# Attention, routed experts and a dense layer: the slots' rows leave the experts' sorted order

### What does this kernel compute?

```python
# attention, per batch b (8) and head h (8): x is 512 x 64, state is 32 x 64 (32 slots)
a      = softmax(scale * x @ state.T);  xread = a @ state      # 512 rows
a2     = softmax(scale * state @ x.T);  sread = a2 @ x         # 32 rows, the slots
x = concat([xread, sread], rows)        # per batch 512 + 32 rows of 512: 4352 rows
# experts
logits = x @ w_gate;  e = argmax(logits)                       # one of 8 experts per row
y = softmax(logits)[e] * sigmoid(x @ w_output_gate)[e] * (relu(x @ w1[e]) @ w2[e])
# dense layer
h = y @ w_in                                                   # 512 -> 2048
g = 0 if h <= -1, h if h >= 1, else (h + 1)**2 / 4
out = g @ w_out                                                # 2048 -> 512
```

### Which lines change?

The dense stage's last block is now made of the 256 slot rows alone; the first eight blocks read the 4096 x rows in the experts' order. For this the ranks put the slots behind all x rows of their expert, and `sorted_info` and the gaps of `sorted_y` are counted over x rows only. Each tile's output is stored a second time, in tile order, to a new buffer `tile_y`, whose part beyond the last sure tile is filled with zeros during attention. The places of the slot rows in `tile_y` are worked out by VectorE in a chain of small operations (`places_of_slots`), an indirect DMA fetches them, and since they come in the order of `out`, their results go out as two plain DMAs, one from ScalarE's and one from SyncE's queue, in place of two indirect ones.

```diff
+    tile_y = nc.dram_tensor("tile_y", [TILES * P, DM], F32, kind="Internal").ap()
-    sorted_info = nc.dram_tensor("sorted_info", [ROWS, 2], F32, kind="Internal").ap()
+    sorted_info = nc.dram_tensor("sorted_info", [XT * P, 2], F32, kind="Internal").ap()
...
+        def store_slots(engine, a):
+
+            engine.dma_start(out.rearrange("(b r) d -> b r d", r=S + NS)[a * (P // NS):(a + 1) * (P // NS), S:S + NS, :],
+                             orow[a][:, :]).then_inc(slots_stored, 16)
...
             for b in range(2, B):                                   # SyncE
                 load_x_next(b, b % 2)
+                if b == 3:
+                    sp.dma_start(tile_y[TT * P:TILES * P, :].rearrange("(t p) d -> p t d", p=P),
+                                 zero[:, :].unsqueeze(1).to_broadcast([P, TILES - TT, DM])).then_inc(tails_zeroed, 16)
...
-            sp.wait_ge(y_stored, 16 * (BIG + E + 2))
+            sp.wait_ge(y_stored, 32 * (BIG + E + 2 + ST))
...
-            sp.wait_ge(y_stored, 16 * tail + 48)
+            sp.wait_ge(y_stored, 32 * tail + 96)
...
-            for j in range(TT - 2, TT):
-                sp.wait_ge(yt_made, j - 1)
-                load_y(j, j % 2)
+            sp.wait_ge(out_copied[1], copied_before(BLOCKS - 1) + 1)
+            store_slots(sp, 1)
...
             scatter(B - 2, 0)                                       # GpSimd
+            scatter(B - 1, 1, last=True)
             pool.wait_ge(slot_rows_copied, 1)
-            pool.wait_ge(slots_found, B)
+            pool.wait_ge(slots_found, B + 1)
             for t in range(ST):
                 pool.indirect_dma_start(out=slot_x[:, :],
...
-            scatter(B - 1, 1, last=True)
...
+            pool.wait_ge(slots_placed, 1)
             pool.sem_inc(scatter_go, 1)
...
+            pool.tensor_copy(info_of[:, XT:TT, :], info[:, XT:TT, :]).then_inc(slot_weights_known, 1)
...
-            for i in range(BLOCKS):
-                for a in range(BIG if i < BLOCKS - 1 else 2):
+            for i in range(BLOCKS - 1):
+                if i == BLOCKS - 3:
+                    pool.wait_ge(load_go, 1)
+                    for t in range(ST):
+                        pool.wait_ge(yt_made, XT + t - 1)
+                        pool.indirect_dma_start(out=yrow[t][:, :], out_offset=None, in_=tile_y[:, :],
+                                                in_offset=bass.IndirectOffsetOnAxis(ap=slot_place[:, t:t + 1], axis=0)
+                                                ).then_inc(slots_loaded[t], 16)
+                for a in range(BIG):
...
             def y_out(t, first_two=False):                          # ScalarE
                 act.wait_ge(down_done, t + 2)
                 if not first_two or t:
-                    act.wait_ge(y_stored, 16 * t)
+                    act.wait_ge(y_stored, 32 * t)
                 nc.scalar.copy(ytile[:, :], pB[:, 0:NB]).then_inc(y_copied, 1)
...
                 act.dma_start(sorted_y[bass.ds(row, P), :], ytile[:, :]).then_inc(y_stored, 16)
+                act.dma_start(tile_y[bass.ds(t * P, P), :], ytile[:, :]).then_inc(y_stored, 16)
...
+            act.wait_ge(tails_zeroed, 16)
             act.wait_ge(half_up, 1)
...
             out_copy(BLOCKS - 1, 0, last_sum=True)
+            act.wait_ge(out_copied[0], copied_before(BLOCKS - 1) + 1)
+            store_slots(act, 0)
...
+            def places_of_slots():                                  # VectorE
+                hit, picks, place, back = onehot[0][:, 0:ST, :], picked[:, 0:ST, :], best[:, 0:ST], best[:, ST:2 * ST]
+                rank = record[:, XT:TT, 2 * E + 1]
+
+                def of_slots(v, to):
+                    link(nc.vector.tensor_tensor(picks, hit, by_e(v, ST), ALU.mult))
+                    link(nc.vector.tensor_reduce(to, picks, AX.X, ALU.add))
+
+                link(nc.vector.tensor_scalar(cnt[2][:, :], cnt[0][:, :], float(P), -float(P), ALU.mult, ALU.add))
+                of_slots(cnt[2], back)
+                link(nc.vector.tensor_tensor(cnt[4][:, :], a[:, :], cnt[0][:, :], ALU.subtract))
+                link(nc.vector.tensor_tensor(back, rank, back, ALU.is_ge))
+                link(nc.vector.tensor_scalar(cnt[4][:, :], cnt[4][:, :], again[:, 0:1], float(P), ALU.add, ALU.mult))
+                of_slots(cnt[4], place)
+                link(nc.vector.tensor_tensor(place, place, rank, ALU.add))
+                of_slots(cnt[6], col[1][:, 0:ST])
+                link(nc.vector.tensor_tensor(back, back, col[1][:, 0:ST], ALU.mult))
+                nc.vector.tensor_tensor(slot_place[:, :], place, back, ALU.add).then_inc(slots_placed, 1)
...
             first_h_lo(1, hs)
+            places_of_slots()
             turn_x(3)
...
             pe.wait_ge(tally_done, B)                               # TensorE
-            rank_rows(SLOT_RANKS, 0, ST, 1).then_inc(ranks_made, 1)
             pe.wait_ge(onehot_done, B + 1)
+            rank_rows(LAST_RANKS, 1, CH, 1).then_inc(ranks_made, 1)
+            for c in range(CH):
+                nc.tensor.matmul(SLOT_RANKS, ones[:, :], onehot[1][:, c:c + 1, :].to_broadcast([P, ST, E]),
+                                 start=(c == 0), stop=False)
+            rank_rows(SLOT_RANKS, 0, ST, 1, begun=True)
             pe.wait_ge(tally_done, B + 2)
-            rank_rows(LAST_RANKS, 1, CH, 0)
+            nc.tensor.matmul(COUNTS_OF_X, ones[:, :], tally[1][:, :], start=True, stop=False)
+            for c in range(CH):
+                nc.tensor.matmul(COUNTS_OF_X, ones[:, :], onehot[1][:, c, :], start=False, stop=(c == CH - 1))
             nc.tensor.matmul(LAST_COUNTS, ones[:, :], tally[2][:, :], start=True, stop=True).then_inc(ranks_made, 1)
```

More of the change, by code:

```diff
@@ L104, in build @@
         info_of = sb(ctx, "info_of", [P, TT, 2])
-        out_row = sb(ctx, "out_row", [P, TT], I32)
+        out_row = sb(ctx, "out_row", [P, XT], I32)
+        slot_place = sb(ctx, "slot_place", [P, ST], I32)
         early = ExitStack()
@@ L261, in build @@
         out_rows_known = sem("out_rows_known")
+        slot_weights_known = sem("slot_weights_known")
+        tails_zeroed = sem("tails_zeroed")
+        slots_placed = sem("slots_placed")
+        slots_loaded = [sem(f"slots_loaded{i}") for i in range(ST)]
+        slots_stored = sem("slots_stored")
         store_go = sem("store_go")
@@ L310, in build @@
         SLOT_RANKS = bank(1)[:, 0:ST * E]
-        LAST_COUNTS = bank(0)[:, CH * E:CH * E + E]
+        LAST_COUNTS = bank(1)[:, ST * E:(ST + 1) * E]
+        COUNTS_OF_X = bank(1)[:, (ST + 1) * E:(ST + 2) * E]
         FIRST_COUNT = bank(0)[:, 0:2]
@@ L416, in _ @@
                 sp.wait_ge(scattered[par], 16 * CH * (B // 2 - 1 - par))
+            sp.wait_ge(tails_zeroed, 16)
             for t in range(2):
@@ L433, in load_y @@
                 sp.dma_start(yrow[k][:, :], sorted_y[bass.ds(j * P, P), :]).then_inc(y_loaded[k], 16)
-            sp.wait_ge(info_scattered, 16 * TT)
-            sp.dma_start(info_of[:, :, :], sorted_info.rearrange("(t p) c -> p t c", p=P)).then_inc(info_loaded, 16)
-            sp.wait_ge(y_stored, 16 * (BIG + E + 2))
+            sp.wait_ge(info_scattered, 16 * XT)
+            sp.dma_start(info_of[:, 0:XT, :], sorted_info.rearrange("(t p) c -> p t c", p=P)).then_inc(info_loaded, 16)
+            sp.wait_ge(y_stored, 32 * (BIG + E + 2 + ST))
             for j in range(2):
@@ L453, in _ @@
                     load_y(first_row(i) + a, a % 2)
-            for j in range(TT - 2, TT):
-                sp.wait_ge(yt_made, j - 1)
-                load_y(j, j % 2)
+            sp.wait_ge(out_copied[1], copied_before(BLOCKS - 1) + 1)
+            store_slots(sp, 1)
             for a in range(BIG):
-                sp.wait_ge(out_stored[a], 16 * (BLOCKS if a < 2 else BLOCKS - 1))
+                sp.wait_ge(out_stored[a], 16 * (BLOCKS - 1))
+            sp.wait_ge(slots_stored, 16 * ST)
         @block.gpsimd
@@ L511, in scatter @@
             def scatter(b, par, last=False):
-                pool.wait_ge(slots_found, b + 2 if last else b + 1)
+                pool.wait_ge(slots_found, b + 1)
                 if not last:
@@ L564, in _ @@
             pool.wait_ge(rows_placed, 1)
+            pool.wait_ge(slots_placed, 1)
             pool.sem_inc(scatter_go, 1)
             def scatter_info(e):
-                for t in range((e - 1) * 5, min(e * 5, TT)):
+                for t in range((e - 1) * 5, min(e * 5, XT)):
                     pool.indirect_dma_start(out=sorted_info[:, :],
@@ L615, in _ @@
             pool.wait_ge(info_loaded, 16)
-            pool.tensor_copy(out_row[:, :], info_of[:, :, 1]).then_inc(out_rows_known, 1)
+            pool.tensor_copy(out_row[:, :], info_of[:, 0:XT, 1]).then_inc(out_rows_known, 1)
             pool.wait_ge(out_rows_known, 1)
-            for i in range(BLOCKS):
-                for a in range(BIG if i < BLOCKS - 1 else 2):
+            pool.wait_ge(slot_weights_known, 1)
+            for i in range(BLOCKS - 1):
```

(24 more changed lines are left out.)

### What did one profiled run look like?

One profiled execution on the slowest core, in us unless ns is written; L12 is line 12 of the kernel. 1 busy time (PEld: TensorE's weight loads), 2 busy tenths in 40 slices (PEclk: granted clock), 3 DMA queues, 4 the chain that ended last, 5 costly groups with the idle time before them and its releaser, 6 DMA issues.

```text
span 1331.5 us, 20311 instructions
## 1 busy us (share of the span) xinstructions
PE 1305.4 (98%) x6374; PEld 1088.9 (82%) x6375; DVE 955.6 (72%) x2022; ACT 410.5 (31%) x640; POOL 387.2 (29%) x213
## 2 busy tenths in 40 slices
PE   8999999999999999999999999999999999999996
PEld 6888888888888888888888888888888888888885
DVE  3666878999888989967677576675775757756342
ACT  3455332223333322422222222222222222222232
POOL 2377581966690839370010100100001001010010
PEclk9999999999999999999999999999999999999998
DMA  6656543445552535520010100100100001010000
GB/s 152 161 159 174 175 125 101 141 143 131 153 142 79 147 105 176 166 95 17 16 40 16 40 17 16 39 16 16 40 16 32 16 16 39 16 40 1 0 32 16
DMA packets 97774, 100.58 MB, mean 76 GB/s; under 512 B 48704, under 2 KB 68160, under 8 KB 97216
## 3 DMA queue, kind: packets, MB, share of 16 engines
q1 hardware_dynamic: 61792, 61.95, 17.2%
q10 hardware_dynamic: 29408, 20.20, 5.6%
q0 software_dynamic: 6528, 17.87, 3.5%
HBM read 69.80 MB, written 30.18 MB: 75 GB/s over the span
## 4 chain that ended last, share of the span: by engine, by line
PE 93%; DVE 2%; ACT 1%; issue 1%; DMA 1%; SPq 1%; another core or an unknown queue 0%; POOL 0%; POOLq 0%; DVEq 0%; ACTq 0%
PE area L1747 27%; PE area L1761 27%; PE area L1696 16%; PE area L1651 16%; PE area L1470 2%; PE area L1440 1%; PE area L1460 1%; DMA xin<-in_x 1%; PE area L1427 1%; PE area L1487 1%; SPq L360 1%; PE area L1494 0%; DVE rowsum L1036 0%; DVE yrow L1299 0%
## 5 line engine op out<-in xcount | busy, mean ns | idle before, releaser
L1761 PE MATMUL area<-W,gs 128*128 128x512 f32 x1632 | 394.0, 389 | 1.7 <-DVE gs L1344 1.7
L1747 PE MATMUL area<-ys,W 128*128 128x512 f32 (+1 forms) x1728 | 394.3, 377 | 0.0
L1747 PEld LDWEIGHTS area<-ys,W 128*128 128x128 f32 x1728 | 313.4, 188 | 61.1
L1761 PEld LDWEIGHTS area<-W,gs 128*128 128x128 f32 x1632 | 305.2, 188 | 65.2 <-DVE gs L1344 2.6
L1252 DVE STREAM_TRANSPOSE area<-hrow 32x256 f32<-32x256 f32 x576 | 262.6, 456 | 41.4 <-ACT hrow L741 32.1
L623 POOL DMA_INDIRECT out<-orow,out_row x34 | 32.8, 964 | 694.9 <-ACT orow L830 606.2
L814 ACT ACTIVATE gate<-gate,half_col 128x512 f32<-128x512 f32 (+1 forms) x144 | 100.7, 700 | 379.3 <-DVE gate L1338 378.2
L1696 PE MATMUL area<-W,hs 128*128 x888 | 210.6, 393 | 0.0
L1338 DVE TENSOR_SCALAR gate<-area 128x512 f32<-128x512 f32 (+1 forms) x144 | 95.3, 662 | 156.7 <-PE area L1747 156.6
L1651 PE MATMUL area<-W,xs 128*128 x864 | 201.9, 389 | 0.0
L1696 PEld LDWEIGHTS area<-W,hs 128*128 128x128 f32 x888 | 164.9, 188 | 40.4 <-issue 7.5
(11 more groups left out here) (199 smaller groups left out, 807.0 us busy)
## 6 DMA issues: line engine op xcount, KB each, us to landing
stage<-in_moe_w SPq DMA_DIRECT2D x64, 256.0 KB
stage<-in_moe_w SPq DMA_DIRECT2D x16, 1024.0 KB
sorted_y<-ytile ACTq DMA_DIRECT2D x38, 256.0 KB
xtile<-slot_x ACTq DMA_DIRECT2D x144, 64.0 KB
yrow<-sorted_y SPq DMA_DIRECT2D x34, 256.0 KB, 2.7
xin<-in_x SPq DMA_DIRECT2D x60, 128.0 KB, 3.1
stage<-in_moe_w_in SPq DMA_DIRECT2D x4, 1024.0 KB
stage<-in_moe_w_out SPq DMA_DIRECT2D x4, 1024.0 KB
```

What stands on the lines that cost most here:

```text
L1747: last = nc.tensor.matmul(HIDDEN[n % 2][:, 0:width], wq[:, wp, :], ys[par][:, yp, k, 0:width], start=(k == 0 and wp == HI and yp == HI), s ...
L1761: last = nc.tensor.matmul(SUMS[a], gs[n % 2][:, gp, a * P:(a + 1) * P], W[:, q // 2 + 2, wp, at:at + DM], start=(n == 0 and gp == HI and w ...
```

### How long did it take before?

| | |
|---|---|
| median of three runs | 1328.63 us |
| the profiled execution, its own time | 1333.59 us |
| its span | 1331.5 us |
| TensorE (PE) busy | 1305.4 us, 98% |
| VectorE (DVE) busy | 955.6 us, 72% |
| ScalarE (ACT) busy | 410.5 us, 31% |
| GpSimd (POOL) busy | 387.2 us, 29% |
| chain that ended last | PE 93%, DVE 2%, ACT 1%, issue 1%, DMA 1% |
| moved by DMA | 100.58 MB, mean 76 GB/s |
| mean granted TensorE clock | 0.995 of full speed (2.4 GHz) |

### What was predicted before the run?

The prediction took TensorE, busy for 98% of the span, to bound the kernel, so only edges could move; -1.2 - 0.3 + 0.3 + 0.5 + 0.5 = -0.2 us gave 1328.4 us, range 1325.5 to 1333.

### Did it help?

About level: a run takes 0.2% less time than it did.

The changed kernel takes 1326.05 us, the median of 20 runs (1325.10 to 1327.80); the kernel before took 1328.58 us beside it (20 runs, 1327.52 to 1330.12). The ratio is 0.998, with a 95% interval of 0.9973 to 0.9987: 2.5 us less, or 0.19%.

What follows compares the result with a forecast made beforehand.

Steps and rivals of the forecast that it cites:

- The term for the end: End of the program: plain store lands about 1323.4, second indirect one about 1324.6; 1.2 us less, up to 2 us.
- up to 0.8 us more: Program's end: possible further gain if GpSimd's queue also holds the end up; 0.3 us of it counted in the sum.
- the doubled stores: Experts' stage: every tile's output is stored twice and the next tile's copy waits for both; +0.5 us likely.
- the zeroing: Attention: zeroing tail tiles puts 2.9 MB on the queue bringing x for the fifth batch; 0 to 1 us, summed as +0.5.
- the extra rank matmuls: Before the first expert's layer: about a dozen more tiny matmuls at some 0.03 us each, +0.3 us.
- The thirteen operations for the slots' places: VectorE: a dozen small operations fall into a stretch where it idles 5 us, costing nothing.
- the same copy's wait before the change: Output copy released at 195.37, 10.7 us after its store's issue at 184.65; a second 256 KB makes it 1 to 2 us later.
- the feared way to 1335 us: Seven later experts: doubled stores outlast a tile's period, 1 us of TensorE each, about 1335 us; slower overall had chance 0.23.

### Why was the prediction right, and which of its terms were not?

The forecast was 1328.4 us, no change that shows, in a range of 1325.5 to 1333 us. The measured 1326.05 us lies in the range, near its fast edge. It was right that TensorE's work is untouched and that only the edges can move. Its central value was 2.4 us too slow, and its reading of the end had the wrong mechanism. That the number came out so near is in part luck: at the end two errors of 5 and 6 us stood against each other.

**The main cause of the gain: GpSimd no longer has the last word.** When GpSimd's last instruction comes late, the program's span ends 8.5 to 8.7 us after it. This held in seven kernels, whether the instruction was an indirect store of 256 KB, an indirect DMA of 1 KB, or a copy of 0.21 us. That copy, put behind the last output copy of a kernel whose results go out by plain stores, took it from 1321.54 to 1326.81 us; moving it 3.4 us earlier made the end 3.4 us earlier. In the kernel before, GpSimd's second indirect store ended its issue at 1322.82 us and the span at 1331.5 us; its data had stopped moving at about 1324.1 us. With the plain stores GpSimd is done 37 us before the last matmuls. The plain stores alone, put into the kernel before (where they put 256 rows in the wrong places), gave 1326.46 us, a ratio of 0.9981 against 0.998 of the whole change; the indirect stores alone, put back into the changed kernel, gave 1329.69 us, and the gain was gone.

**The term for the end was mis-sized, twice over.** I had the end follow the landing of the last store, at 2.7 us for either kind, and so priced the change at the 1.2 us by which GpSimd's second issue waits for its first. The stretch from the last matmuls to the end went from 13.3 to 10.9 us, 2.4 us. Behind that number are two errors of opposite sign. GpSimd's two indirect stores were worth 7.3 us: with each last tile as four plain stores of 32 rows instead, the stretch is 6.0 us. Of these, some 1.2 us are the wait of the second issue that I had priced, and some 6 us GpSimd's late end. The "up to 0.8 us more" that I allowed for GpSimd's queue was the right place and an eighth of the size. And the plain stores of the change do not land in 2.7 us but in some 7, at a DMA share of 0.25, which leaves 4.9 of the 7.3 us unearned. The cause is the outermost dimension of their target: it is 4, the batches. The 2.7 us came from a load whose outermost dimension is the 128 partitions; equal bytes were not enough to make it comparable. The change thus kept about a third of what it could have had: with each store as four of 32 rows the kernel took 1321.54 us, with the eight of them shared between two queues 1320.69 us, and with the slots' rows in an order that makes the outermost dimension 16, 1320.84 us.

**What should have been seen before the run.** In the trace of before the span ended 9.6 us after the start of the last issue, and I had 2.7 us of it explained. The other 6.9 us I took for a constant of every program. Nothing in the profile said so: a gap at the end that no row explains is an open term, not a floor. In a kernel without any last store, whose GpSimd was long done, the span ended 0.4 us after the last copy.

**The costs.** I priced the doubled stores at 0.5 us, the zeroing at 0.5 us and the extra rank matmuls at 0.3 us. Together the first two, added alone to the kernel before, made it 0.7 us slower with an interval from -0.3 to +2.1 us, which fits the terms without proving them. In that trace one copy of a tile's output came 0.9 us late behind its doubled store, and TensorE stood still for 0.23 us. I had read the same copy's wait before the change as one that left little to spare, and expected 1 to 2 us more; before, the store had made it only 0.1 us late. In the changed kernel itself that copy waited for no store at all, and from the first expert's matmuls to the last group it took 1163.75 us, where it took 1163.73 us before. So the doubled store costs 0 to 0.3 us, and the feared way to 1335 us, a lost microsecond at each of seven experts, did not happen: the next tile's copy comes a whole period of 11 us later. The extra rank matmuls are nine. All that stand there now take 0.44 us in the chain; with the old ranking code the last part alone takes 0.29 us, and with the part before it and the gap between them 0.43 us. So the nine cost 0.15 us at most. The thirteen operations for the slots' places fell into VectorE's idle time, as forecast: its wait there shrank from 5.11 to 2.57 us. Attention took between 148.9 and 154.5 us from trace to trace, twelve of thirteen of them within 148.9 to 151.9 us and that of the kernel before the longest. Against that spread the zeroing's share can't be read; it wasn't tried alone and stays open.

### What carries over to other kernels?

Read the end of a program as a stage of its own: take the last instruction of every engine and ask how long after each the span ends; if GpSimd is among the late ones, as in the seven kernels here, give its last work to another engine or do it earlier, even if it is tiny. When a plain DMA takes over from an indirect one, look at the outermost dimension on both sides, not only at the bytes: 4 there meant 7 us of traffic where 16 or 32 meant 2 to 3. And when a profiled execution is 5 us off its kernel's median, compare stretches between common landmarks rather than spans.

### What did the runs show of the hardware?

After GpSimd's last instruction the span went on for 8.5 to 8.7 us, and for most of that no row of the profile shows any work (in the kernel before, none after 1324.1 us); after VectorE's last copy it can end within 0.4 us (1316.12 to 1316.5 us, in the kernel without last stores), and after the traffic of plain stores within about 1 us. All of this was seen in variants of one program on one core. What happens in those 8.5 us was not tried, and no row shows it.

In every trace one scaling of a 128x512 tile by VectorE, at the start of the dense stage, takes ten times its usual time. In the kernel before:

```profile
590.45 4.65 DVE L1299 TENSOR_SCALAR yrow<-yrow,info_of 128x512 f32<-128x512 f32 x1
```

Its median is 0.49 us. It began 0.24 us after a subtraction on GpSimd, and it ended 0.28 us after the end of that:

```profile
590.21 4.61 POOL L496 TENSOR_TENSOR W<-stage,W 128x2048 fp32r<-128x2048 f32 x1
```

TensorE waited 0.7 us for what came behind it. The Trainium skill, "SBUF — State Buffer", section "SBUF: two separate sides", says that the port pair that VectorE and GpSimd share is an exclusive lock: the first to start, a GpSimd operation or one of certain kinds on VectorE, has it for the whole instruction, and the other blocks. This row fits, with 4.65 us against 0.49 us; no kernel here moved it to test that, and no row shows that the scaling is of such a kind.
